# Banded attention in front of two expert layers: probabilities scaled before they are transposed, value products that give columns of x

**Profile.** One profiled execution on the slowest core, in us unless ns is written; L12 is line 12 of the kernel. 1 busy time (PEld: TensorE's weight loads), 2 busy tenths in 40 slices (PEclk: granted clock), 3 DMA queues, 4 the chain that ended last, 5 costly groups with the idle time before them and its releaser, 6 DMA issues.

```text
span 620.4 us, 11673 instructions
## 1 busy us (share of the span) xinstructions
PE 613.0 (99%) x3517; PEld 532.8 (86%) x3517; DVE 424.5 (68%) x938; ACT 366.6 (59%) x674; POOL 294.2 (47%) x227
## 2 busy tenths in 40 slices
PE   9999999999999999999999999999999999999997
PEld 6888888888888888887888898999889898889895
DVE  8768766665786666644765568767876668866664
ACT  5665555554655555555454557756685656866663
POOL 7236555555555555535555535353445253444341
PEclk9999999999999999999999999999999999999999
DMA  7879443222222221002233310000010000100001
GB/s 178 218 228 270 143 143 102 68 68 73 73 74 81 78 68 44 0 35 77 97 102 102 102 35 1 1 0 2 1 69 2 0 1 1 50 21 0 0 0 68
DMA packets 20046, 41.51 MB, mean 67 GB/s; under 512 B 3040, under 2 KB 9312, under 8 KB 20000
## 3 DMA queue, kind: packets, MB, share of 16 engines
q1 hardware_dynamic: 19424, 40.75, 22.1%
q10 hardware_dynamic: 576, 0.20, 0.2%
HBM read 37.80 MB, written 3.15 MB: 66 GB/s over the span
## 4 chain that ended last, share of the span: by engine, by line
PE 94%; DVE 4%; issue 1%; ACT 1%; POOL 0%; DVEq 0%; ACTq 0%; POOLq 0%
PE ps_y L624 14%; PE ps_y L616 13%; PE ps_y L618 13%; PE ps_h L591 7%; PE ps_h L596 7%; PE ps_h L601 7%; PE ps_b L565 4%; PE ps_h L815 4%; PE ps_h L817 4%; PE ps_h L816 4%; PE ps_b L549 3%; PE ps_s L815 2%; PE ps_s L817 2%; PE ps_s L816 2%; PE ps_y L565 1%; PE ps_s L540 1%
## 5 line engine op out<-in xcount | busy, mean ns | idle before, releaser
L616 PE MATMUL ps_y<-g_hi,wout_hi 128*128 128x512 f32 x384 | 151.1, 393 | 0.1
L618 PE MATMUL ps_y<-g_hi,wout_lo 128*128 128x512 f32 x384 | 150.4, 392 | 0.0
L624 PE MATMUL ps_y<-g_lo,wout_hi 128*128 128x512 f32 x384 | 106.6, 399 | 0.9 <-DVE g_lo L1405 0.9
L1398 DVE TENSOR_SCALAR g_hi<-square,gate 128x512 fp32r<-128x512 f32 x48 | 42.8, 893 | 87.0 <-ACT square L972 87.0
L1541 POOL TENSOR_TENSOR k_lo<-qk_raw,qk_hi 128x512 fp32r<-128x512 f32 x31 | 45.8, 1477 | 99.4 <-DVE qk_hi L1097 99.4
L1559 POOL TENSOR_TENSOR wout_lo<-w_raw,wout_hi 128x512 fp32r<-128x512 f32 x48 | 64.5, 1345 | 48.1 <-ACT wout_hi L940 48.1
L616 PEld LDWEIGHTS ps_y<-g_hi,wout_hi 128*128 128x128 f32 x384 | 72.2, 188 | 15.2 <-issue 0.7
L618 PEld LDWEIGHTS ps_y<-g_hi,wout_lo 128*128 128x128 f32 x384 | 72.2, 188 | 14.0
L624 PEld LDWEIGHTS ps_y<-g_lo,wout_hi 128*128 128x128 f32 x384 | 69.7, 188 | 14.3 <-DVE g_lo L1405 1.4
L1553 POOL TENSOR_TENSOR win_parts<-w_raw,win_parts 128x512 fp32r<-128x512 f32 x48 | 65.5, 1364 | 17.4 <-ACT win_parts L854 13.5
L1026 ACT ACTIVATE relu<-h_sums 128x512 f32<-128x512 f32 x48 | 30.4, 633 | 58.1 <-DVE h_sums L1437 55.9
(11 more groups left out here) (184 smaller groups left out, 1465.7 us busy)
## 6 DMA issues: line engine op xcount, KB each, us to landing
w_raw<-w_in SPq DMA_DIRECT2D x32, 512.0 KB, 3.9
qk_raw<-qk_in SPq DMA_DIRECT2D x67, 192.0 KB, 3.3
values<-v_in SPq DMA_DIRECT2D x40, 132.0 KB, 2.1
out<-staged SPq DMA_DIRECT2D x12, 256.0 KB, 2.3
w_raw<-qk_in SPq DMA_DIRECT2D x4, 192.0 KB, 4.8
qk_raw<-qk_in SPq DMA_DIRECT2D x4, 128.0 KB, 3.5
w_raw<-qk_in SPq DMA_DIRECT2D x4, 128.0 KB, 3.0
values<-v_in SPq DMA_DIRECT2D x6, 66.0 KB, 2.8
```

The lines of the kernel that those rows point to most:

```text
L616: nc.tensor.matmul(ps_y[:, k, 0:n], wout_hi[:, j % 2, k * P:(k + 1) * P], g, start=bank_read is not None, stop=False)
L618: nc.tensor.matmul(ps_y[:, k, 0:n], wout_lo[:, j % 2, k * P:(k + 1) * P], g, start=False, stop=False)
L624: nc.tensor.matmul(ps_y[:, k, 0:n], wout_hi[:, j % 2, k * P:(k + 1) * P], g_lo[:, j % 2, 0:n], start=False, stop=stop).then_inc(down_done, 1)
L1398: nc.vector.tensor_scalar(g_hi[:, j % 2, 0:size], squares, s_gate, b_gate, ALU.mult, ALU.add).then_inc(g_hi_done, 1)
```

**Starting point.**

- median of 3 executions: 622.0 us (621.99 to 622.23)
- the profiled execution: 622.24 us, its span 620.4 us
- TensorE busy: 613.0 us, 99% of the span
- VectorE, ScalarE, GpSimd busy: 424.5, 366.6, 294.2 us (68%, 59%, 47%)
- granted TensorE clock: 1.00 in every stretch read (2.4 GHz)
- chain that ended last: TensorE 94%, VectorE 4%
- value products in the page's chain (ps_b, L565): 4% of the span

**Task.**

```python
def _attn_ref(q, k, v, n_global, n_local):      # q, k, v: (2, 8, 768, 64)
    scores = scale * np.matmul(q, k.transpose(0, 1, 3, 2)) + bias       # bias: -slope of the head * distance
    scores = np.where(keep, scores, -1000000000.0)   # the first n_global=8 keys, and the n_local=96 before the query
    scores = scores - np.max(scores, axis=-1, keepdims=True)
    a = np.exp(scores)
    a = a / (np.sum(a, axis=-1, keepdims=True) + 1e-09)
    return np.matmul(a, v)
x = attn_out.transpose(0, 2, 1, 3).reshape(1536, 512)
r = np.maximum(x @ w_in, 0.0);  x = (s * (r * r) + b) @ w_out           # w_in 512x2048, w_out 2048x512
r = np.maximum(x @ w2_in, 0.0); x = (r * r) @ w2_out
```

**Change tried.** For the pairs from 16 on, the exponentials are written by ScalarE back into the scores' PSUM bank, with their sums taken on the way, 1e-9 is added to the sums, and VectorE takes the reciprocals and scales the exponentials on their way to SBUF, ahead of the transposes. The scaled probabilities are transposed in the order segment, head, and the value products take the values of both heads as the stationary operand and the transposed probabilities as the moving one, so that they give columns of x (features on partitions); head h's block is the h-th 64 partitions and the h-th 128 columns. ScalarE and VectorE split these blocks straight into x_hi and x_lo, pair by pair. The transposes of row blocks, the normalisation and the splits by tile are left only for the first 16 pairs. The values are laid out with the two heads side by side and the ones outside them. Parts for the general path and unchanged lines are left out.

```diff
+        def scaled(n):
+            return n - LED
+        def x_of_head(x, tile, j, h):
+            return xt_part(x, tile)[h * D:(h + 1) * D, j]
+        def out_of_head(bank, h):
+            return bank[h * D:(h + 1) * D, h * P:(h + 1) * P]
...
-                pe.wait_ge(scores_read, 2 * n)
+                pe.wait_ge(probs_scaled, 2 * scaled(n))
...
+            def transpose_scaled(n, j, bank):
+                pe.wait_ge(probs_scaled, 2 * scaled(n) + 2)
+                for seg in range(2):
+                    for h in range(2):
+                        c = 2 * seg + h
+                        last = nc.tensor.transpose(bank[:, c * P:(c + 1) * P],
+                                                   probs[:, j % 2, h * WIN + seg * P:h * WIN + (seg + 1) * P], ident[:])
+                last.then_inc(pt_ready, 1)
+            def weigh_scaled(n, j, bank, v):
+                pe.wait_ge(pt_copied, n + 1)
+                for seg in range(2):
+                    first = 2 * seg * VB + VB - D
+                    last = nc.tensor.matmul(bank[:, 0:2 * P], v[:, first:first + 2 * D],
+                                            probs_t[:, j % 2, 2 * seg * P:(2 * seg + 2) * P],
+                                            start=(seg == 0), stop=(seg == 1))
+                last.then_inc(pv_ready, 1)
...
+                opens = is_first(g) and j == 0 and layer_of(u) == 0
+                if opens:
+                    if attention:
+                        pe.wait_ge(xp_hi_done, 2 * HP * NG * u)
+                    else:
+                        pe.wait_ge(xt_hi_done, (tokens[0] + tokens[1]) // P)
...
+                    if n == LED:
+                        transpose_scaled(n, n % HP, t_bank[n % 2])
+                        return
...
-                        led_value_products(LED, ps_b)
+                        pe.wait_ge(led_v_loaded[place(LED)], 16 * (LED // PLACES + 1))
+                        weigh_scaled(LED, before_j, ps_b, led_values(LED))
                     else:
                         pe.wait_ge(v_loaded[before_j], 16 * (tile - LEAD + (1 if j > 1 else 0)))
-                        value_products(n - 1, before_j, ps_b, values[:, before_j])
+                        weigh_scaled(n - 1, before_j, ps_b, values[:, before_j])
                 def turn():
                     if new:
-                        pe.wait_ge(rows_ready, n)
-                        transpose_probs(n, j, ps_b)
+                        pe.wait_ge(xp_lo_done, 2 * scaled(n))
+                        transpose_scaled(n, j, ps_b)
                 if boundary:
                     down_hi(s - 1, before_j, CT)
-                    transpose_rows(tile - 1, ps_h[:, 1], s)
                     down_lo(s - 1, before_j, CT, True)
-                    up(u, s, g, j, turn)
+                    up(u, s, g, j, attention, turn)
...
-                    if pending and j == 1:
-                        pe.wait_ge(xt_lo_done, tile)
                     if begun or not attention:
                         up(u, s, g, j)
-                    if pending and j == 0:
-                        transpose_rows(tile - 1, ps_h[:, 1], s)
...
+            def exponentials_to_scale(n, j, bank):
+                for h in range(2):
+                    act.wait_ge(scores_read, 2 * n + 2)
+                    nc.scalar.activation(bank[:, h * WIN:(h + 1) * WIN], scores[:, j % 2, h * WIN:(h + 1) * WIN],
+                                         ACT.Exp, bias=nmax[:, j % 2, h:h + 1], scale=-1.0,
+                                         accum_out=sums[:, j % 2, h:h + 1]).then_inc(probs_ready, 1)
+                act.wait_ge(probs_ready, 2 * n + 2)
+                nc.scalar.activation(sums[:, j % 2], sums[:, j % 2], ACT.Copy, bias=1.0e-9).then_inc(sums_ready, 1)
...
+            def split_pair_hi(n, tile, j, bank):
+                act.wait_ge(pv_ready, n + 1)
+                for h in range(2):
+                    nc.scalar.copy(x_of_head(x_hi, tile, j, h), out_of_head(bank, h)).then_inc(xp_hi_done, 1)
...
-                if boundary:
-                    split_xt_hi(tile - 1, ps_h[:, 1])
+                if pending:
+                    split_pair_hi(n - 1, tile - 1 if j == 0 else tile, (j - 1) % HP, ps_b)
                 if new:
-                    exponentials(n, j)
+                    exponentials_to_scale(n, j, ps_s)
...
+            def scale_probs(n, j, bank):
+                dve.wait_ge(sums_ready, scaled(n) + 1)
+                nc.vector.reciprocal(inverse[:], sums[:, j % 2]).then_inc(scale_link, 1)
+                dve.wait_ge(scale_link, scaled(n) + 1)
+                wait(dve, pt_ready, n - 1)
+                for h in range(2):
+                    nc.vector.tensor_scalar(probs[:, j % 2, h * WIN:(h + 1) * WIN], bank[:, h * WIN:(h + 1) * WIN],
+                                            inverse[:, h:h + 1], None, ALU.mult).then_inc(probs_scaled, 1)
+            def split_pair_lo(n, tile, j, bank):
+                for h in range(2):
+                    dve.wait_ge(xp_hi_done, 2 * scaled(n) + h + 1)
+                    nc.vector.tensor_tensor(x_of_head(x_lo, tile, j, h), out_of_head(bank, h),
+                                            x_of_head(x_hi, tile, j, h), ALU.subtract).then_inc(xp_lo_done, 1)
...
                 normalise_led(LED - 3)
+                scale_probs(LED, LED, s_bank[LED % 2])
                 normalise_led(LED - 2)
...
-                if boundary:
-                    normalise(n - 1, HP - 1, tile - 1, ps_b)
                 if new:
                     negated_scores(n, j, ps_s)
-                if pending and not boundary:
-                    normalise(n - 1, (j - 1) % HP, tile - 1 if j == 0 else tile, ps_b)
-                if boundary:
-                    split_xt_lo(tile - 1, ps_h[:, 1])
+                if pending:
+                    split_pair_lo(n - 1, tile - 1 if j == 0 else tile, (j - 1) % HP, ps_b)
                 if new and not is_last_pair(u, g, j):
                     split_next(tile, j)
+                if new:
+                    scale_probs(n, j, ps_s)
                 if is_first(g) and j == (0 if attention else 1) and u:
                     for k in range(KC):
                         split_y_lo(u, k)
-                if pending and not is_first(g) and j == 0:
-                    split_xt_lo(tile - 1, ps_h[:, 1])
                 prepared = preparation(u, g, j)
                 if prepared is not None:
                     prepare(prepared)
...
-        padded = np.zeros(a.shape[:-1] + (VB,), a.dtype)
-        padded[..., :D] = a
-        padded[..., D] = 1.0
-        return padded.transpose(0, 1, 2, 4, 3, 5).reshape(-1, P, 2 * VB)
+        padded = np.ones(a.shape[:3] + (P, 2 * VB), a.dtype)
+        padded[..., VB - D:VB + D] = a.transpose(0, 1, 2, 4, 3, 5).reshape(a.shape[:3] + (P, 2 * D))
+        return padded.reshape(-1, P, 2 * VB)
```

More of the change, by code:

```diff
@@ L90, in block_mixed_stack @@
         nmax = sb("nmax", [P, 2, 2])
+        sums = sb("sums", [P, 2, 2])
+        inverse = sb("inverse", [P, 2])
         rowsum = sb("rowsum", [P, 1])
@@ L232, in block_mixed_stack @@
         rows_ready = sem("rows_ready")
+        sums_ready = sem("sums_ready")
+        scale_link = sem("scale_link")
+        probs_scaled = sem("probs_scaled")
+        xp_hi_done = sem("xp_hi_done")
+        xp_lo_done = sem("xp_lo_done")
         xt_ready = sem("xt_ready")
@@ L482, in head @@
                                  ).then_inc(all_loaded, 16)
-                    v_own = v_in[:, :, h * VB:h * VB + D].rearrange(
+                    v_own = v_in[:, :, VB - D + h * D:VB + h * D].rearrange(
                         "(i b p) r d -> b p r i d", b=B, p=HP)
@@ L568, in value_products, with transpose_rows @@
                 last.then_inc(pv_ready, 1)
-            def transpose_rows(tile, bank, relus=0):
-                wait(pe, relu_done, relus)
+            def transpose_rows(tile, bank):
                 pe.wait_ge(rows_ready, HP * tile + HP)
@@ L577, in transpose_rows, with up @@
                 last.then_inc(xt_ready, 1)
-            def up(u, s, g, j, between=lambda: None):
+            def up(u, s, g, j, attention=0, between=lambda: None):
                 tokens = tokens_of(u)
                 wait(pe, relu_done, s - 1)
-                if is_first(g) and j == 0 and layer_of(u) == 0:
-                    pe.wait_ge(xt_hi_done, (tokens[0] + tokens[1]) // P)
+                opens = is_first(g) and j == 0 and layer_of(u) == 0
[4 more added lines that the diff above has]
+                        pe.wait_ge(xt_hi_done, (tokens[0] + tokens[1]) // P)
                 pe.wait_ge(win_hi_done, s + 1)
@@ L592, in up @@
                                      start=(k == 0), stop=False)
-                if is_first(g) and j == 0 and layer_of(u) == 0:
-                    pe.wait_ge(xt_lo_done, (tokens[0] + tokens[1]) // P)
+                if opens:
+                    if attention:
+                        pe.wait_ge(xp_lo_done, 2 * HP * NG * u)
```

(22 more changed lines are left out.)

**After the run.** Change in run time: -0.28%.

The changed kernel takes 620.32 us (median of 9, 620.01 to 620.55) against 622.0 us: the ratio is 0.9972, 95% interval 0.9964 to 0.9981. It is faster by 1.7 us, where 624.2 us was forecast. Of nine executions of the kernel before taken beside it, one lasted 867.57 us and is not in the ratio. The profiled execution took 620.55 us, its span is 618.5 us (before 620.4 us).

The account below looks back on a forecast made before the run. TensorE was taken to bound the kernel (busy 99% of the span). 622.0 us plus 0.2 net arithmetic (+3.5, -2.9, -0.4) plus 2.3 of waits gave 624.5 us, shaded to 624.2 us, range 622.7 to 626.0 us.

Parts of the forecast that it names:

- value products as two fp32 products of 256 columns, 32 pairs: TensorE's value products: 0.91 us in the new form against 0.80 us, 0.11 us more for each of 32 pairs, +3.5 us.
- turn of row blocks gone, 8 tiles: TensorE's turn of four row blocks, 0.36 us a tile, goes away for 8 tiles: -2.9 us, number-form change -0.4 us.
- waits for the scaled probabilities: TensorE stalls 0.8 us in each second step after lead and round boundary, 0.7 us in the lead's tail: +2.3 us.
- the change between number forms: A little of this work goes away with the row turn on 8 tiles, estimated at -0.4 us.
- The way to the other side: VectorE reaches late steps earlier, the lead's tail hides its scaling, only cancelling arithmetic remains: 622.0 us; within 0.2% chance 0.27.

**Why the prediction was wrong.**

The main cause of the outcome is that TensorE no longer turns row blocks: with the four transposes of each of the eight tiles put back into the changed kernel it takes 624.1 us instead of 620.3 us, 3.8 us, which is more than the gain of 1.7 us. The value products as columns of x bring a little more, and the longer way to the probabilities takes 2.7 us back.

The terms, in us. The prediction's are its own; the measured ones are the difference that each experiment made, or where none isolates it, what the traces show:

| | predicted | measured | from |
|---|---|---|---|
| value products as two fp32 products of 256 columns, 32 pairs | +3.5 | -0.9 | old form put back: 621.2 us |
| turn of row blocks gone, 8 tiles | -3.3 | -3.8 | turn put back: 624.1 us |
| waits for the scaled probabilities | +2.3 | +2.7 | scaling left out: 617.6 us |
| score products, 0.48 to 0.46 us a step | - | -0.6 | traces, 31 steps |
| second layer, 220.9 to 221.7 us | - | +0.8 | traces |
| sum | +2.5 | -1.8 | times 622.0 to 620.3 us, spans 620.4 to 618.5 us |

**The step that failed is the price of the value products.** The prediction took 0.80 us for the old form and 0.91 us for the new one, 0.11 us more for each of 32 pairs. Both numbers were distances from the first record of the group (one product instruction in the trace) to the first of the next group, but the next groups were of different kinds: in the attention steps the value products are followed by up products in fp32r, in the lead the fp32 score products are followed by fp32 transposes. Behind the value products part of their cost shows up inside the next group. Before, the value products of one step began at 219.98 us and the first up products at 220.78 us; the timeline of TensorE goes on with the second group of up products:

```profile
221.80 1.08 PE L596 MATMUL ps_h<-x_lo,win_parts 128*128 128x512 f32 x4
```

The same three groups in the timeline after:

```profile
218.48 1.02 PE L576 MATMUL ps_b<-probs_t,values 128*128 128x256 f32 x4
219.16 1.28 PE L631 MATMUL ps_h<-x_hi,win_parts 128*128 128x512 f32 x4
220.28 1.09 PE L639 MATMUL ps_h<-x_lo,win_parts 128*128 128x512 f32 x4
```

Before, then, the next group begins 0.80 us after the value products, and its four products take 1.02 us where four like them take 0.91 to 0.92 us; after, it begins 0.68 us after them and takes 1.12 us. Over both groups it is 1.82 and 1.80 us. Less the 0.92 us of such a second group, the old form costs 0.90 us and the new one 0.88 us: the 0.91 us taken for the new form was 0.03 us too high, and the 0.80 us taken for the old one left out 0.10 us that stood in the group behind. The new form moves 512 columns where the old one moved 264, but in half as many records (4 and 8), and it costs the same or less. With the old form put back the kernel took 621.2 us, 0.9 us more than the changed kernel's 620.3 us; the traces alone give 32 times 0.02, or 0.6 us. The error of this one term is 4.4 us, more than the whole distance of 3.9 us between forecast and result.

**The row turn was right in kind and 0.5 us too small.** The prediction had 0.36 us a tile to the next product's start, and an estimate of 0.05 us a tile for the change between number forms. The product after that one starts 0.08 us late as well, and the whole, with some 0.03 us spread over the next ones, is 0.47 us a tile: a step with the turn took 7.79 us and one without 7.32 us. With the turns put back into the changed kernel the eight came to 3.8 us. It is the same kind of reading error as above, with less at stake.

**The mechanism of the waits was right, the sizes were not.** The prediction said that the chain fits into an ordinary step and not into the second steps of the two rounds that hold attention (after the lead and after the boundary) nor into the lead's tail, where it expected 0.8, 0.8 and 0.7 us. Only there does TensorE lose time to the scaled probabilities, with 0.96, 1.32 and 0.4 us against the kernel before. Without sums and scaling the kernel took 617.6 us, 2.7 us less: 0.94, 1.25 and 0.63 us at the three places and 0.08 us given back behind them, with the ordinary steps unchanged at 7.27 us. VectorE's timeline of the changed kernel at the boundary's second step shows why that one is the longest:

```profile
158.92 0.69 DVE L1371 TENSOR_TENSOR x_lo<-ps_y,x_hi 128x512 fp32r<-128x512 f32 x1 [1.79 <-ACT x_hi L990]
159.89 0.69 DVE L1371 TENSOR_TENSOR x_lo<-ps_y,x_hi 128x512 fp32r<-128x512 f32 x1 [0.29 <-ACT x_hi L990]
160.50 0.54 DVE L1468 TENSOR_SCALAR g_hi<-square,gate 128x512 fp32r<-128x512 f32 x1
160.96 0.54 DVE L1472 TENSOR_SCALAR g_f<-square,gate 128x512 f32<-128x512 f32 x1
161.53 0.69 DVE L1475 TENSOR_TENSOR g_lo<-g_f,g_hi 128x512 fp32r<-128x512 f32 x1
162.14 0.42 DVE L1169 CUSTOM_DVE_ANT_0 work<-ps_s,tables 128x256 f32<-128x256 f32 x1
...
162.83 0.60 DVE L1205 TENSOR_TENSOR x_lo<-ps_b,x_hi 64x128 fp32r<-64x128 f32 x2
163.46 0.56 DVE L1154 CAST qk_hi<-qk_raw 128x768 fp32r<-128x768 f32 x1
164.06 0.42 DVE L1156 TENSOR_TENSOR qk_hi<-qk_raw,qk_hi 64x256 fp32r<-64x256 f32 x1
164.51 0.17 DVE L1195 RECIPROCAL inverse<-sums 128x2 f32<-128x2 f32 x1
164.71 0.88 DVE L1199 TENSOR_SCALAR work<-ps_s,inverse 128x256 f32<-128x256 f32 x2
```

It stood idle for 1.79 us, until ScalarE had split the layer's output y, and then works without a gap from 159.89 us to the end of the scaling at 165.6 us, on the last split of y, the gate, the maxima, the pair's split, the next pair's split, and then the scaling that TensorE waits 1.12 us for. With the maxima put ahead of the gate the kernel took 619.6 us: the step after the lead fell from 8.20 to 7.51 us (7.26 us without scaling), and this wait stayed at 1.12 us. With the scaling also put ahead of the next pair's split it took 620.6 us: this wait went, but the scores of the next pair then waited 0.62 us for their keys and a later pair 0.53 us for its scaling. So what holds TensorE up here is a full queue of VectorE's that starts late, and neither of the two orders got rid of the loss. That its amount is the limit, and no order would do, is argued and not shown; less work in it, or an earlier split of y, was not tried.

**The way to the other side that the prediction named was not the one that came true.** It said that the waits might vanish and leave 622.0 us. They came in full; the value products and the row turn, which were thought to cancel, were together 4.7 us in favour of the change.

**What stays open.** The second layer, whose instructions are the same, takes 0.8 us more in the changed kernel and in all five variants made of it (221.7 to 221.8 us against 220.9 us). Shifting the tiles of the kernel before by the 24 bytes that the change adds did not bring this about: its second layer took 220.3 us, and the kernel 621.4 us instead of 622.05 us. So the place of operands moves the time by 0.1%, and whether the place of the code does the rest was not tried. The -0.6 us of the score products is read from traces alone and is of the size of that effect, and the 0.9 us of the value products is not much above it: that they are not 3.5 us dearer is shown, that they are cheaper is less sure.

**What to carry to other kernels.**

Where one engine is full, price a group of its instructions by what a whole step gains or loses with it, or over the next two groups, and not by the distance to the next start: here a tail of 0.1 to 0.2 us of a group stood in the group behind, and 0.13 us misread a pair, times 32 pairs, turned a gain into a forecast loss. The longer chain on other engines cost nothing here in a step with room; look for the steps where its engine arrives with a backlog, and count the backlog, since a new order can merely move the wait: after the lead it took most of the wait away (0.7 us), in round 1 it did not. When the expected differences are half a microsecond in six hundred, shift the tiles of the kernel before without touching an instruction, and see what placement alone does.

**What the runs showed of the hardware.**

- Two fp32 products of 256 columns cost TensorE no more than four of 66 columns: over themselves and the group behind 1.80 and 1.82 us.
- VectorE's passes between SBUF tiles were slower while GpSimd worked. In the run with the scaling put first the same three gate passes of 128x512 took 0.55, 0.54 and 0.69 us with GpSimd idle, and 1.40, 1.50 and 1.66 us while GpSimd worked from 164.64 us to 169.0 us. VectorE's timeline of that run:

```profile
160.75 0.55 DVE L1473 TENSOR_SCALAR g_hi<-square,gate 128x512 fp32r<-128x512 f32 x1
161.20 0.54 DVE L1477 TENSOR_SCALAR g_f<-square,gate 128x512 f32<-128x512 f32 x1
161.78 0.69 DVE L1480 TENSOR_TENSOR g_lo<-g_f,g_hi 128x512 fp32r<-128x512 f32 x1
...
163.22 0.87 DVE L1199 TENSOR_SCALAR work<-ps_s,inverse 128x256 f32<-128x256 f32 x2
...
165.05 1.40 DVE L1473 TENSOR_SCALAR g_hi<-square,gate 128x512 fp32r<-128x512 f32 x1
166.37 1.50 DVE L1477 TENSOR_SCALAR g_f<-square,gate 128x512 f32<-128x512 f32 x1
167.90 1.66 DVE L1480 TENSOR_TENSOR g_lo<-g_f,g_hi 128x512 fp32r<-128x512 f32 x1
```

The Trainium skill, "GPSIMD Engine Reference", section "Specifications", says that GpSimd's SBUF interfaces are shared with VectorE and contended by VectorE instructions in a two-port mode or with two SBUF inputs. The trace agrees for the pass with two SBUF inputs (0.69 and 1.66 us); of the two others it shows only that they are slowed, not their mode. The two scaling passes, which read PSUM, were not slower: 0.87 us with GpSimd idle in this run, 0.88 us in the changed kernel, where GpSimd worked from 164.10 us on and they ran from 164.71 us.

- Pace and placement: 256-column fp32r products start 0.115 to 0.120 us apart, by kernel and stage, with no wait shown; and 24 unused bytes a partition changed the time from 622.05 to 621.4 us.
